# One copy of v's rows for both 64-query blocks of a tile, transposes by block in 64-row tiles, and q, k and v of four pairs on the chip

## The chip, the cores and the metric

The kernel runs on one NeuronCore of one Trainium2 chip. The metric is the device time of one execution in microseconds. A core has a matrix engine (TensorE, PE in the profile, with PEld for its weight loads), a vector engine (VectorE, DVE), an engine for functions of one operand (ScalarE, ACT), a general engine (GpSimd, POOL) and one that mostly issues transfers (SyncE, SP). Each engine runs its own list of instructions in order; they meet at semaphores. Operands lie in SBUF (128 partitions); TensorE writes into PSUM, from where VectorE or ScalarE evacuate.

## What is computed

Attention with a bias that falls with distance, over 2 batches x 8 heads, 768 positions, 64 dimensions. A query sees the 96 positions up to itself and the first 8 positions. Then two MLPs over the 1536 tokens:

```python
scores = q @ k.T / sqrt(64) - slope[head] * dist     # dist clipped for the global keys
scores = where(is_global | is_local, scores, -1e9)   # n_global 8, n_local 96
x = softmax(scores) @ v                              # -> [1536, 512]
h = x @ w_in                                         # 512 -> 1024
solu = h * softmax(h)
x = layernorm(solu) * g_ln @ w_out                   # 1024 -> 512
h = x @ w1                                           # 512 -> 2048
out = leaky(h, alpha) @ w2                           # 2048 -> 512
```

All in 32-bit floats. The MLP matmuls split each operand into a high part and a remainder (hi and lo) and add three products.

## The kernel before

Two heads make a pair; a pair has 6 tiles of 128 queries, a tile two blocks of 64 queries (c = 0, 1), and a step takes 2 tiles (e = 0, 1) of both heads (j = 0, 1). That gives 24 steps, 3 to a pair, 8 pairs. A block of queries sees a window of 168 keys: for block 0 the 96 before the tile, the 8 global ones and its own 64; for block 1 the 32 before, the 8 and all 128. So a tile's 128 partitions (queries) hold two different orders of keys.

Step m goes through the engines like this, and every engine takes its part in the order of steps:

- TensorE, `scores(m)`: 8 matmuls of 64 x 64 weights and 168 columns into PSUM (a pair's first step waits for `glob_ready`).
- VectorE, `maxes`: adds the bias table and takes the row maximum, four times a step.
- ScalarE, `exps`: four exponentials with row sums, into `pr`. Behind the last one of a pair it copies the 8 global keys of the next pair into their places (`glob_keys`), for which it waits for q and k of that pair.
- VectorE, `inverses`: `den` and its reciprocal. Then `evac_p1` of the step two earlier, and then the maxima of the next step.
- GpSimd, `normalise`: four multiplications of `pr`. Behind some steps it splits a piece of w_in, w_out or x into hi and lo (`IN_AT`, `OUT_AT`, `X_AT` say behind which).
- TensorE, `transposes(m-2)`: the even and the odd keys apart (h = 0, 1), 8 transposes of 128 x 84. ScalarE evacuates h = 0 (`evac_p0`), VectorE h = 1.
- TensorE, `values(m-4)`: 16 matmuls. As the two blocks have their keys in different orders, v is on the chip twice, `vw[0]` and `vw[1]`, with 84 rows each (two keys a row).

TensorE's order within a step is `scores(m)`, `values(m-4)`, `transposes(m-2)`. At step 22 it begins the first MLP (`up`), for which it needs w_in whole and both splits of the first 256 tokens of x; scores 23, the last transposes and values stand between pieces of `up`.

SyncE issues all loads in one order by hand. q, k and v are held for two pairs: the load of q and k of pair u waits for the scores of pair u-2, that of v for its values; parts of w_in and w_out stand between them.

The lines that matter: 479 scores, 491 transposes, 510 values, 555 `up`, 698 the exponentials, 706 and 1002 the two evacuations, 726 the copy of the global keys, 986 the maxima, 994 `den`, 407 the normalisation, 362 and 365 the two halves of a split (cast, subtraction), 250 to 265 the loads.

## Time and profile before

| | |
|---|---|
| time, median of 3 runs | 518.51 us (518.43 to 518.87) |
| the profiled execution | 519.25 us, of which the span is 517.4 us |
| TensorE busy | 491.3 us (95%) |
| VectorE, ScalarE, GpSimd busy | 259.9, 142.2, 184.5 us |
| attention, first scores to first `up` | 11.2 to 97.1 us |
| its instructions on TensorE | scores 384 records, transposes 192, values 768 |
| 16 DMA engines busy | 30.40 MB, mean 59 GB/s, nearly all before 130 us and in single bursts behind |

An fp32 matmul leaves two records in the trace, a transpose one. Records overlap, so the time of a group is read from the start of one to the start of the next. A row of the timeline has the start in us, the length in us, engine, line, operation, operands, the count that it merges, and in brackets the idle time before it with what ended it. "issue" there is a wait for nothing that the profile shows.

### The profile page before, as it was taken

The page shows a single profiled execution, that of the slowest core. Times are in us where ns is not written, and L with a number is a line of the kernel's source. Part 1 is how long each engine was busy: PE and PEld are TensorE (multiplying, and loading weights), DVE is VectorE, ACT ScalarE, POOL GpSimd, SP SyncE. Part 2 cuts the span into 40 slices and gives each one's busy share as a digit, 9 for nine tenths or more (in the row PEclk, how much of TensorE's full clock was granted, in tenths as well). Part 3 has the DMA queues.
Part 4 walks back from the last instruction along what each step waited for, and adds up shares of the span by engine and source line. Part 5 has one row for each costly group of instructions (what it writes and reads, how often), then busy time and mean ns, then how long its engine had stood idle before and what let it go on. Part 6 is the DMA issues. An engine that isn't in the chain of part 4 may idle for free.

```text
span 517.4 us, 8913 instructions
## 1 busy us (share of the span) xinstructions
PE 491.3 (95%) x3480; PEld 418.2 (81%) x3480; DVE 259.9 (50%) x690; ACT 142.2 (27%) x362; POOL 184.5 (36%) x261
## 2 busy tenths in 40 slices
PE   4587989999999999999999999999999999999997
PEld 4366767888989898998988888888888888888885
DVE  3576676676867566666254443433433434334331
ACT  1665656634242341423110010121100102101002
POOL 4567577599999202112399900000000000000000
PEclk8697897999999999999999999999999999999999
DMA  2997687306000000026200000002000002000002
GB/s 65 286 209 192 178 224 198 79 1 245 1 1 2 1 0 1 1 93 236 79 0 1 0 1 0 1 3 78 1 1 1 0 2 81 1 0 1 0 0 82
DMA packets 18223, 30.40 MB, mean 59 GB/s; under 512 B 1920, under 2 KB 8832, under 8 KB 18176
## 3 DMA queue, kind: packets, MB, share of 16 engines
q1 hardware_dynamic: 17216, 29.38, 19.4%
q8 instruction: 30, 0.49, 0.4%
q10 hardware_dynamic: 960, 0.39, 0.3%
q14 instruction: 17, 0.14, 0.1%
HBM read 26.62 MB, written 3.15 MB: 58 GB/s over the span
## 4 chain that ended last, share of the span: by engine, by line
PE 84%; DVE 5%; issue 4%; ACT 3%; DMA 2%; SPq 1%; DVEq 0%; ACTq 0%
PE bank L669 25%; PE bank L651 25%; PE bank L555 12%; PE bank L582 11%; PE bank L491 3%; PE bank L510 3%; PE bank L479 3%; ACT pr L698 2%; PE bank L567 2%; DMA kT<-in_k 1%; DVE den L994 1%; DMA lim_i<-in_n_global 1%; DVE pT L1002 1%; DVE stats L1048 1%; DVE solu L1041 1%
## 5 line engine op out<-in xcount | busy, mean ns | idle before, releaser
L1128 DVE TENSOR_SCALAR gw<-bank,acol 128x512 f32<-128x512 f32 x48 | 36.0, 750 | 158.5 <-PE bank L651 158.5
L847 ACT ACTIVATE gh<-gw 128x512 fp32r<-128x512 f32 x48 | 30.4, 633 | 216.3 <-DVE gw L1130 216.3
L651 PE MATMUL bank<-xh,w1h 128*128 128x512 f32 x192 | 74.9, 390 | 0.0
L651 PE MATMUL bank<-xh,w1l 128*128 128x512 f32 x192 | 74.7, 389 | 0.0
L651 PE MATMUL bank<-xl,w1h 128*128 128x512 f32 x192 | 74.7, 389 | 0.0
L669 PE MATMUL bank<-w2h,gh 128*128 128x512 f32 x192 | 74.7, 389 | 0.0
L669 PE MATMUL bank<-w2l,gh 128*128 128x512 f32 x192 | 74.7, 389 | 0.0
L669 PE MATMUL bank<-w2h,gl 128*128 128x512 f32 x192 | 74.7, 389 | 0.0
L582 PE MATMUL bank<-lnh,woh 128*128 128x256 f32 x192 | 54.4, 283 | 0.2 <-issue 0.2
L582 PE MATMUL bank<-lnh,wol 128*128 128x256 f32 x192 | 54.3, 283 | 0.0
L582 PE MATMUL bank<-lnl,woh 128*128 128x256 f32 x192 | 54.3, 283 | 0.0
L407 POOL TENSOR_SCALAR pr<-pr,inv 128x168 f32<-128x168 f32 x96 | 39.7, 432 | 36.9 <-DVE inv L997 36.9
L698 ACT ACTIVATE pr<-sb,nmx 128x168 f32<-128x168 f32 x96 | 40.6, 423 | 40.2 <-DVE nmx L986 37.7
L669 PEld LDWEIGHTS bank<-w2l,gh 128*128 128x128 f32 x192 | 36.0, 188 | 7.6
L651 PEld LDWEIGHTS bank<-xh,w1h 128*128 128x128 f32 x192 | 36.1, 188 | 7.4
L669 PEld LDWEIGHTS bank<-w2h,gh 128*128 128x128 f32 x192 | 36.0, 188 | 7.5
L651 PEld LDWEIGHTS bank<-xh,w1l 128*128 128x128 f32 x192 | 36.0, 188 | 7.5
L651 PEld LDWEIGHTS bank<-xl,w1h 128*128 128x128 f32 x192 | 36.0, 188 | 7.4
L669 PEld LDWEIGHTS bank<-w2h,gl 128*128 128x128 f32 x192 | 36.0, 188 | 7.4
L479 PE MATMUL bank<-kT,qT 64*64 64x168 f32 x384 | 23.3, 370 | 16.0 <-issue 11.6
L582 PEld LDWEIGHTS bank<-lnh,woh 128*128 128x128 f32 x192 | 36.8, 192 | 0.8 <-issue 0.6
L362 POOL CAST xh<-x_or_spare 128x512 fp32r<-128x512 f32 x24 | 15.2, 633 | 61.9 <-ACT x_or_spare L797 61.9
(100 smaller groups left out, 843.2 us busy)
## 6 DMA issues: line engine op xcount, KB each, us to landing
w_raw<-in_moe_w_in SPq DMA_DIRECT2D x4, 1024.0 KB, 7.0
w_raw<-in_moe_w_out SPq DMA_DIRECT2D x4, 1024.0 KB, 10.2
vw<-in_v SPq DMA_DIRECT2D x8, 384.0 KB
out<-ostg SPq DMA_DIRECT2D x12, 256.0 KB, 2.1
qT<-in_q SPq DMA_DIRECT2D x7, 384.0 KB, 4.7
kT<-in_k SPq DMA_DIRECT2D x7, 384.0 KB, 6.0
wi_raw<-in_moe_w_in SPq DMA_DIRECT2D x4, 512.0 KB, 8.3
wo_raw<-in_moe_w_out SPq DMA_DIRECT2D x4, 512.0 KB, 5.7
```

The source lines that it names most:

```text
L362: nc.gpsimd.tensor_copy(hi, raw).then_inc(whi_done, 1)
L407: last = nc.gpsimd.tensor_scalar(p, p, inv[:, m % 2, 2 * e + j:2 * e + j + 1], 1.0, ALU.mult, ALU.mult)
L479: last = nc.tensor.matmul(sps(m, e, j)[HALF * c:HALF * (c + 1), :], qT[dims, par, P * i + HALF * c:P * i + HALF * (c + 1)], kT[dims, par, ...
L491: last = nc.tensor.transpose(ptps[h][0:ROWS, e, j, :], pr[:, (2 * m + e) % PR, j, h:WIN:2], ident[:, :])
L510: last = nc.tensor.matmul(ops[m % 2][D * j:D * (j + 1), e, cols], vw[c][0:ROWS, par, i, j, D * h:D * (h + 1)], pT[0:ROWS, m % 2, e, j, col ...
L555: last = nc.tensor.matmul(hps[t][:, 512 * n:512 * (n + 1)], x, w[:, kk, 512 * n:512 * (n + 1)], start=(kk == 0 and x is hi and w is wih), ...
L582: last = nc.tensor.matmul(x2ps[m // 2][:, GT * n:GT * (n + 1)], w[:, kk, P * m:P * (m + 1)], y[:, kk, :], start=(kk == 0 and w is woh and ...
L651: last = nc.tensor.matmul(gps[n % 4], w[:, q, kk, P * c:P * (c + 1)], x, start=(kk == 0 and w is w1h and x is hi), stop=(kk == KD - 1 and ...
L669: last = nc.tensor.matmul(ops2[t], y[n % GRING][:, P * t:P * (t + 1)], w[:, f, :], start=(f == 0 and y is gh and w is w2h), stop=(f == K2 ...
L698: last = nc.scalar.activation(pr[:, n % PR, j, :], sb[:, n % RING, j, :], ACT.Exp, bias=nmx[:, n % RING, j:j + 1], scale=-1.0, accum_out=r ...
L847: nc.scalar.activation(gh[n % GRING][:, :], gw[:, n % 2, :], ACT.Copy).then_inc(gh_ready, 1)
L1128: nc.vector.tensor_scalar(dst, src, 0.0, acol[:, f:f + 1], ALU.min, ALU.mult).then_inc(gneg_done, 1)
```

## The change

- v is on the chip once, 116 rows a tile: 48 rows of the 96 positions before, 4 global rows, all 64 rows of the tile. Three DMAs a pair bring it instead of six.
- For that, each block's window of probabilities is transposed on its own, into 116 rows in one common order of keys. Block 1's keys begin 64 places later in this order than block 0's, so `pr` has 64 zeros ahead of each window and behind the last one, and a block's transpose reads 232 places from where its zeros begin or its window begins. There are 16 transposes a step, each of 64 rows with a 64 x 64 identity, block 0 on rows 0 to 63 of the array and block 1 on rows 64 to 127, each into its own PSUM bank. One semaphore (`t_done`) at the end replaces the two (`t0_done` behind the first four, `t1_done`).
- The evacuations take a block each (not h): ScalarE block 0, VectorE block 1, 116 rows, 512 elements a partition as before.
- `values` does 8 matmuls of 128 columns instead of 16 of 64.
- q, k and v are held for four pairs (`DEEP`), and their loads wait for the pair four earlier. q and k of pair 1 are issued ahead of v of pair 0, whose load no longer waits for `zeros_ready`. The four parts of w_in go out behind v of pairs 2 to 5, all of w_out behind v of pair 7.
- GpSimd splits w_in behind steps 7 to 18 instead of 2 to 15, x behind 19 and 21 instead of 18 and 20, and all eight pieces of w_out behind attention (one was at step 17).
- Buffers move: `pr` to where w1's high part will lie, `pT` in one piece to the place of `pr`, and others; GpSimd clears the new zeros at the start.

```diff
-    ROWS = WIN // 2
+    ROWS = (BEFORE[0] + GLOB + P) // 2
+    SHIFT = (BEFORE[0] - BEFORE[1]) // 2
+
+    ZEROS = 2 * SHIFT
+    PLACE = ZEROS + WIN
+    DEEP = 4
     RING = 4
...
-        qT = at("qT", M2 + 12288, [P, 2, S])
-        sb = at("sb", M2 + 18432, [P, RING, 2, WIN])
...
-        vw = [at(f"vw{c}", M2 + 32768 + 12288 * c, [P, 2, TILES, 2, P]) for c in range(2)]
-        pT0 = at("pT0", M1 + 45056, [P, 2, 2, 2, P])
...
+        qT = at("qT", M2 + 12288, [P, DEEP, S])
+        sb = at("sb", M2 + 57344, [P, RING, 2, WIN])
+        vw = at("vw", M2 + 32768, [P, DEEP, TILES, 2, P])
+        pr = at("pr", M2, [P, 2 * PR * PLACE + ZEROS])
+
+        pT = at("pT", XH + 16384, [P, 2, 2, 2, 2, P])
...
-        pr = at("pr", XH + 16384, [P, PR, 2, WIN])
...
-        pT1 = at("pT1", WK + 20480, [P, 2, 2, 2, P])
...
-        ptps = [banks[1][:, h, :].rearrange("p (e j n) -> p e j n", e=2, j=2) for h in range(2)]
+        ptps = [banks[1][:, c, :].rearrange("p (e j h n) -> p e j h n", e=2, j=2, h=2) for c in range(2)]
...
-        t0_done, t1_done, p0_evac, p1_evac = sem("t0_done"), sem("t1_done"), sem("p0_evac"), sem("p1_evac")
+        t_done, p0_evac, p1_evac = sem("t_done"), sem("p0_evac"), sem("p1_evac")
...
+        def window(n, j):
+
+            at0 = PLACE * (2 * (n % PR) + j) + ZEROS
+            return pr[:, at0:at0 + WIN]
...
             def load_qk(u):
-                par = u % 2
-
-                wait(sp, s_done, PER_PAIR * (u - 1))
+                par = u % DEEP
+
+                wait(sp, s_done, PER_PAIR * (u - DEEP + 1))
                 sp.dma_start(qT[:, par, :], q[u, :, :]).then_inc(qk_in[par], 16)
                 sp.dma_start(regions(u)[:, :, GLOB:REG], k[u, :, :].rearrange("p (t n) -> p t n", n=P))\
                   .then_inc(qk_in[par], 16)
...
-                par = u % 2
-
-                wait(sp, pv_done, PER_PAIR * (u - 1))
+                par = u % DEEP
+
+                wait(sp, pv_done, PER_PAIR * (u - DEEP + 1))
                 vu = v[u, :, :, :, :]
-                glob = vu[0:GLOB // 2, 0:1, :, :].to_broadcast([GLOB // 2, TILES, 2, P])
-                for dst, before, cur in zip(vw, BEFORE, (HALF, P)):
-                    r = before // 2
-                    sp.dma_start(dst[0:r, par, 1:TILES, :, :], vu[HALF - r:HALF, 0:TILES - 1, :, :])\
-                      .then_inc(v_in[par], 16)
-                    sp.dma_start(dst[r:r + GLOB // 2, par, :, :, :], glob).then_inc(v_in[par], 16)
-                    sp.dma_start(dst[r + GLOB // 2:ROWS, par, :, :, :], vu[0:cur // 2, :, :, :])\
-                      .then_inc(v_in[par], 16)
+                r = BEFORE[0] // 2
+                sp.dma_start(vw[0:r, par, 1:TILES, :, :], vu[HALF - r:HALF, 0:TILES - 1, :, :])\
+                  .then_inc(v_in[par], 16)
+                sp.dma_start(vw[r:r + GLOB // 2, par, :, :, :],
+                             vu[0:GLOB // 2, 0:1, :, :].to_broadcast([GLOB // 2, TILES, 2, P])).then_inc(v_in[par], 16)
+                sp.dma_start(vw[r + GLOB // 2:ROWS, par, :, :, :], vu).then_inc(v_in[par], 16)
...
             sp.wait_ge(s_done, 1)
-            sp.wait_ge(zeros_ready, 1)
+            load_qk(1)
             load_v(0)
-            load_qk(1)
             sp.dma_start(gcol[:, :], g_ln).then_inc(vec_in, 16)
             sp.dma_start(acol[:, :], alpha).then_inc(vec_in, 16)
-            load_weights(wi_raw, w_in, wi_in, 0)
-            for u in range(PAIRS - 1):
-                if u + 2 < PAIRS:
-                    load_qk(u + 2)
-                if u + 1 < PARTS:
-                    load_weights(wi_raw, w_in, wi_in, u + 1)
-                else:
-                    load_weights(wo_raw, w_out, wo_in, u + 1 - PARTS)
-                load_v(u + 1)
+            for u in range(1, PAIRS):
+                if u + 1 < PAIRS:
+                    load_qk(u + 1)
+                load_v(u)
+                if 2 <= u < 2 + PARTS:
+                    load_weights(wi_raw, w_in, wi_in, u - 2)
+            for n in range(PARTS):
+                load_weights(wo_raw, w_out, wo_in, n)
...
-            for par in range(2):
-                for dst, before in zip(vw, BEFORE):
-                    last = nc.gpsimd.memset(dst[0:before // 2, par, 0, :, :], 0.0)
+            nc.gpsimd.memset(vw[0:BEFORE[0] // 2, :, 0, :, :], 0.0)
+
+            for n in range(2 * PR + 1):
+                last = nc.gpsimd.memset(pr[:, PLACE * n:PLACE * n + ZEROS], 0.0)
             last.then_inc(zeros_ready, 1)
...
-                        p = pr[:, (2 * m + e) % PR, j, :]
+                        p = window(2 * m + e, j)
...
-            IN_AT = {2: 0, 4: 1, 6: 2, 8: 3, 10: 4, 12: 5, 14: 6, 15: 7}
-            OUT_AT = {17: 0}
-            X_AT = {18: 0, 20: 1}
+            IN_AT = {7: 0, 9: 1, 10: 2, 12: 3, 13: 4, 15: 5, 16: 6, 18: 7}
+            X_AT = {19: 0, 21: 1}
             for m in range(STEPS):
                 normalise(m)
                 if m in IN_AT:
                     split_in(IN_AT[m])
-                if m in OUT_AT:
-                    split_out(OUT_AT[m])
...
-            for n in range(len(OUT_AT), K1):
+            for n in range(K1):
                 split_out(n)
...
                 pe.wait_ge(pn_ready, m + 1)
                 wait(pe, p0_evac, m)
                 wait(pe, p1_evac, m)
-                for h, done in enumerate((t0_done, t1_done)):
-                    for e in range(2):
-                        for j in range(2):
-                            last = nc.tensor.transpose(ptps[h][0:ROWS, e, j, :], pr[:, (2 * m + e) % PR, j, h:WIN:2],
-                                                       ident[:, :])
-                    last.then_inc(done, 1)
+                for e in range(2):
+                    for j in range(2):
+                        at0 = PLACE * (2 * ((2 * m + e) % PR) + j)
+                        for h in range(2):
+                            for c in range(2):
+
+                                rows = slice(HALF * c, HALF * (c + 1))
+                                first = at0 + h + (ZEROS if c == 0 else 0)
+                                last = nc.tensor.transpose(ptps[c][0:ROWS, e, j, h, :],
+                                                           pr[rows, first:first + 2 * ROWS - 1:2], ident[rows, rows])
+                last.then_inc(t_done, 1)
...
-                    pe.wait_ge(v_in[par], 96 * (u // 2 + 1))
+                    pe.wait_ge(v_in[par], 48 * (u // DEEP + 1))
...
                 for e in range(2):
                     i = (2 * m + e) % TILES
-                    for c in range(2):
-                        cols = slice(HALF * c, HALF * (c + 1))
-                        for h, pT in enumerate((pT0, pT1)):
-                            for j in range(2):
-                                last = nc.tensor.matmul(ops[m % 2][D * j:D * (j + 1), e, cols],
-                                                        vw[c][0:ROWS, par, i, j, D * h:D * (h + 1)],
-                                                        pT[0:ROWS, m % 2, e, j, cols], start=(h == 0), stop=(h == 1))
+                    for h in range(2):
+                        for j in range(2):
+                            last = nc.tensor.matmul(ops[m % 2][D * j:D * (j + 1), e, :],
+                                                    vw[0:ROWS, par, i, j, D * h:D * (h + 1)],
+                                                    pT[0:ROWS, m % 2, e, j, h, :], start=(h == 0), stop=(h == 1))
                 last.then_inc(pv_done, 1)
...
-                wait(act, t1_done, n // 2 - 2)
...
-                    last = nc.scalar.activation(pr[:, n % PR, j, :], sb[:, n % RING, j, :], ACT.Exp,
+                    last = nc.scalar.activation(window(n, j), sb[:, n % RING, j, :], ACT.Exp,
...
-                act.wait_ge(t0_done, m + 1)
-                nc.scalar.activation(pT0[0:ROWS, m % 2, :, :, :], ptps[0][0:ROWS, :, :, :], ACT.Copy).then_inc(p0_evac, 1)
+                act.wait_ge(t_done, m + 1)
+                nc.scalar.activation(pT[0:ROWS, m % 2, :, :, :, 0:HALF], ptps[0][0:ROWS, :, :, :, :], ACT.Copy)\
+                    .then_inc(p0_evac, 1)
...
-                dve.wait_ge(t1_done, m + 1)
-                nc.vector.tensor_copy(pT1[0:ROWS, m % 2, :, :, :], ptps[1][0:ROWS, :, :, :]).then_inc(p1_evac, 1)
+                dve.wait_ge(t_done, m + 1)
+                nc.vector.tensor_copy(pT[0:ROWS, m % 2, :, :, :, HALF:P], ptps[1][0:ROWS, :, :, :, :])\
+                    .then_inc(p1_evac, 1)
```

## Rows read from the trace of the kernel before

**Rows 1.** busy time by stretch: us, busy us of each engine (instructions), clock, DMA share, GB/s

```profile
11.10:97.10 86.00, 70.42 (x1143) 57.08 (x1144) 58.00 (x273) 50.84 (x206) 57.38 (x111) 0.84 0.76 201
...
97.10:130.40 33.30, 33.28 (x315) 27.31 (x313) 21.59 (x62) 14.38 (x34) 27.14 (x37) 1.00 0.32 107
```

**Rows 2.** the waits, whole execution: us in total, times, longest

```profile
ACT kT L726 <- DMA kT<-in_k: 1.2, 1, 1.2
```

**Rows 3.** ScalarE's timeline across a change of pair

```profile
58.22 0.23 ACT L726 ACTIVATE kT<-kT 128x48 f32<-128x48 f32 x1
```

**Rows 4.** VectorE's timeline: den of steps 2, 4, 5, 6, 9, 11 to 14 and 21

```profile
20.76 0.17 DVE L994 TENSOR_SCALAR den<-rsum 128x4 f32<-128x4 f32 x1 [1.09 <-ACT pr L698]
...
29.07 0.17 DVE L994 TENSOR_SCALAR den<-rsum 128x4 f32<-128x4 f32 x1 [0.81 <-ACT pr L698]
...
33.16 0.81 DVE L994 TENSOR_SCALAR den<-rsum 128x4 f32<-128x4 f32 x1 [0.81 <-ACT pr L698]
...
36.93 0.17 DVE L994 TENSOR_SCALAR den<-rsum 128x4 f32<-128x4 f32 x1 [0.81 <-ACT pr L698]
...
48.29 0.49 DVE L994 TENSOR_SCALAR den<-rsum 128x4 f32<-128x4 f32 x1
...
58.35 0.17 DVE L994 TENSOR_SCALAR den<-rsum 128x4 f32<-128x4 f32 x1 [0.59 <-ACT pr L698]
...
61.66 0.17 DVE L994 TENSOR_SCALAR den<-rsum 128x4 f32<-128x4 f32 x1 [0.58 <-ACT pr L698]
...
64.79 0.84 DVE L994 TENSOR_SCALAR den<-rsum 128x4 f32<-128x4 f32 x1 [0.82 <-ACT pr L698]
...
68.59 0.17 DVE L994 TENSOR_SCALAR den<-rsum 128x4 f32<-128x4 f32 x1 [0.82 <-ACT pr L698]
...
94.68 0.67 DVE L994 TENSOR_SCALAR den<-rsum 128x4 f32<-128x4 f32 x1 [0.57 <-ACT pr L698]
```

**Rows 5.** GpSimd's timeline: the subtraction of the split behind step 12

```profile
64.33 1.27 POOL L365 TENSOR_TENSOR wil<-wi_raw,wih 128x512 fp32r<-128x512 f32 x1
```

**Rows 6.** TensorE's timeline: pieces of attention, and the first `up`

```profile
11.19 2.52 PE L479 MATMUL bank<-kT,qT 64*64 64x168 f32 x32 [5.27 <-issue]
...
45.01 0.80 PE L479 MATMUL bank<-kT,qT 64*64 64x168 f32 x16 [2.09 <-issue]
...
49.52 1.40 PE L479 MATMUL bank<-kT,qT 64*64 64x168 f32 x16
...
52.76 1.94 PE L491 MATMUL bank<-ident,pr 128*84 128x128 f32 x8
...
54.63 1.40 PE L479 MATMUL bank<-kT,qT 64*64 64x168 f32 x16
...
58.55 0.80 PE L479 MATMUL bank<-kT,qT 64*64 64x168 f32 x16 [0.40 <-issue]
...
59.28 1.15 PE L510 MATMUL bank<-pT,vw 84*64 84x64 f32 x32
...
60.36 1.11 PE L491 MATMUL bank<-ident,pr 128*84 128x128 f32 x8
...
61.40 0.80 PE L479 MATMUL bank<-kT,qT 64*64 64x168 f32 x16
...
68.79 0.80 PE L479 MATMUL bank<-kT,qT 64*64 64x168 f32 x16 [1.13 <-issue]
...
79.53 1.14 PE L479 MATMUL bank<-kT,qT 64*64 64x168 f32 x16 [1.13 <-issue]
...
97.13 0.71 PE L555 MATMUL bank<-wih,xh 128*128 128x512 f32 x2
```

**Rows 7.** busy time by stretch, columns as in Rows 1

```profile
45.60:56.00 10.40, 10.40 (x122) 8.03 (x114) 5.45 (x25) 4.75 (x18) 6.74 (x15) 0.51 0.45 113
...
79.80:86.70 6.90, 6.90 (x90) 5.32 (x84) 4.62 (x20) 2.92 (x12) 6.32 (x13) 0.51 0.59 161
```

**Rows 8.** line 491, weight loads of the transposes: ns shortest/median/longest

```profile
L491 PEld LDWEIGHTS bank<-ident,pr x192: 154/156/196, 17.0 to 112.3; 128*84 128x84 f32 x192
```

More of the change, by code:

```diff
@@ L200, in attention_then_two_mlps @@
         first_in = [sem(f"first_in{m}") for m in range(PER_PAIR)]
-        qk_in = [sem("qk_in0"), sem("qk_in1")]
-        v_in = [sem("v_in0"), sem("v_in1")]
+        qk_in = [sem(f"qk_in{n}") for n in range(DEEP)]
+        v_in = [sem(f"v_in{n}") for n in range(DEEP)]
         wi_in, wo_in, w1_in, w2_in = ([sem(f"{w}_in{n}") for n in range(PARTS)] for w in ("wi", "wo", "w1", "w2"))
@@ L375, in split_out @@
                     pool.wait_ge(vec_in, 32)
-                if n == 6:
-                    pool.wait_ge(pv_done, STEPS)
                 pool.wait_ge(wo_in[n * PARTS // K1], 16)
@@ L461, in scores @@
                 u, i0 = divmod(2 * m, TILES)
-                par = u % 2
+                par = u % DEEP
                 if u == 0:
@@ L693, in exps @@
             def exps(n):
-                wait(act, t1_done, n // 2 - 2)
+                wait(act, t_done, n // 2 - 2)
                 for j in range(2):
                     act.wait_ge(max_done, 2 * n + j + 1)
-                    last = nc.scalar.activation(pr[:, n % PR, j, :], sb[:, n % RING, j, :], ACT.Exp,
+                    last = nc.scalar.activation(window(n, j), sb[:, n % RING, j, :], ACT.Exp,
                                                 bias=nmx[:, n % RING, j:j + 1], scale=-1.0,
@@ L724, in glob_keys @@
                 else:
-                    act.wait_ge(qk_in[u % 2], 32 * ((u + 1) // 2))
+                    act.wait_ge(qk_in[u % DEEP], 32 * ((u if u % DEEP == 0 else u + DEEP) // DEEP))
                 nc.scalar.activation(regions(u)[:, :, 0:GLOB],
```

21 lines of the change are left out of this document (10 added, 11 removed).

## The prediction

> **What bounds the kernel now.** I read the stretches first [rows 1]: from 11.1 us, where the scores begin, to 97.1 us attention runs with PE busy 70.42 of 86.00 us at a mean granted clock of 0.84; behind 97.1 us PE is full at 1.00 (33.28 of 33.30 us), so all after that is a fixed length of TensorE work. The change can therefore act in three places: when the first MLP matmul starts, how much attention work is left behind it, and whether the clock stays up there.
>
> What paces the 86 us? Not the transfers: `glob_keys`, the only consumer through which a late q or k shows, waited for a DMA of k once in pairs 1 to 7, for 1.2 us [rows 2], and no wait on v or v_in is among the waits of PE. At a change of pair the glob copy has no idle time ahead of it (its row shows none in brackets [rows 3]) and comes directly behind the exponentials of step 11, whose den starts at 58.35 [rows 4]: ScalarE's order holds the next scores, not their data.
>
> The pace is a loop through two engines. I follow the start of `den` of step m, called d(m) [rows 4]; d(m) waits for exponential 2m+1, and the next step's biased maxima come behind den, inverse and the evacuation of pT1 on VectorE. A plain step takes 64.79 - 61.66 = 3.13 us. A step across a change of pair takes 61.66 - 58.35 = 3.31 (ScalarE's glob copy, then scores, before the maxima). A den that lies under GpSimd's subtraction of a split (64.33 to 65.60 us [rows 5]) lasts until it ends, 0.84 instead of 0.17, and the step that follows takes 68.59 - 64.79 = 3.80: +0.67 for a split; across a change of pair only 36.93 - 33.16 = 3.77, +0.46. The step with a `bias_of` takes 33.16 - 29.07 = 4.09, +0.96. PE needs less at full clock [rows 6]: scores 0.73, values 1.08, transposes 1.04 (differences of starts from 58.55 to 61.40), 2.85 a step. Only at 1.2 GHz is PE the bound: 54.63 - 49.52 = 5.11 us a step. That level stands at 45.6 to 56.0 and 79.8 to 86.7 us (0.51 in both [rows 7]), the first after PE had stood idle 2.09 us, the second after 1.13 us [rows 6], though another 1.13 us at 68.79 was followed by no fall; d(9) to d(11) then took 58.35 - 48.29 = 10.06 us.
>
> **The change, part by part.**
>
> Loads of q, k, v four pairs deep. This removes the 1.2 us wait of pair 1, as k goes out ahead of v; the other six pairs had none to remove. v is issued with 3 DMAs instead of 6 and 0.66 MB a pair instead of 0.97 (from the shapes of the slices); SP waits less for s_done and pv_done, and no longer for zeros_ready. The first w_in part is now behind three pairs of q, k (0.79 MB each) and three of v: 4.9 MB with itself, 24 us at the 201 GB/s of attention [rows 1], so about 39 us; its first use, behind the normalisation of step 7, is at d(7) + 2.0 = 40.3 in the sum below. Covered by about 1 us; late by 3 us it would hold one normalisation, which transposes two steps later absorb. Price 0, at most +3. The w_out parts go out behind the last v, some 20 us before their use.
>
> GpSimd's zeroing grows from 5 to 15 memsets before zeros_ready. PE's first scores start at 11.19 after 5.27 us of "issue" [rows 6], so some us are free; price 0.
>
> Values: 8 matmuls of 128 columns instead of 16 of 64. Per column of a record, values cost 1.08 us / (32 x 64) = 0.53 ns, transposes 1.04 / (8 x 128) = 1.02, scores 0.73 / (16 x 168) = 0.27 [rows 6]: one stream, two and four beside each other, as many as there are tiles, and short records cost no more a column than long ones. So 16 records of 128 columns take what 32 of 64 took: -0.04 us a step for some gaps; bounds 0 and, if the number of instructions were what costs, -0.54.
>
> Transposes: 16 with 64 moving and 116 stationary columns, for 8 with 128 and 84. The moving columns stay 1024. Lower bound: two tiles stream beside each other, 0.54. Upper: the wider weight loads come one by one and nothing hides them, 16 x 155 ns [rows 8] = 2.48. The nearest row is the 84-column load, hidden in steps of 130 ns. A pair of tiles so takes 68 ns by its streams, and 130 x 116 / 84 = 180 if that load only just fitted. I take 112, nearer to the streams, as no row shows a load as the bound: 8 pairs, 0.9. At 1.2 GHz, where the old transposes took 54.63 - 52.76 = 1.87, about 1.0 if streams halve. The Trainium skill (TensorEngine Tiling (Array Packing), Key Properties) says that different tiles load weights and multiply in parallel; the scores' 0.27 ns agrees for 64 x 64 tiles. By it alone the lower bound would hold, and the sum would come out 1.1 us shorter (three transposes behind the first MLP matmul).
>
> Both evacuations keep 512 elements a partition; ScalarE's now waits for all 16 transposes, which end over 1 us before its turn. Price 0; at 1.2 GHz up to +0.5.
>
> Splits. None of w_in's eight comes before step 7 or right ahead of a change of pair; X moves from 18 and 20 to 19 and 21, w_out's first behind attention. So nine dens up to d(20) are blocked: 8, 10, 11, 13, 14, 16, 17, 19, 20; four are followed by a plain step, five by a change of pair. The eighth w_out split behind the loop (its subtraction, cast and product, some 2.7 us) falls in the stretch up to 130.4 us, of which GpSimd had 33.30 - 27.14 = 6.2 us free [rows 1] and `down` takes it last of eight. Price 0; uncovered it would cost at most its 2.7 us.
>
> Sum from d(2) = 20.76, which nothing of this touches, to d(21): 7 x 3.31 + 12 x 3.13 + 4 x 0.67 + 5 x 0.46 + 2 x 0.96 + 0.6 (step 3's scores at 1.2 GHz as before, 1.40 for 0.80) = 68.2, so d(21) = 89.0 against 94.68: -5.7. This supposes that the clock stays up. At the step with bias 3 PE stands idle from the end of the transposes, d(7) + 2.1, to the scores, d(8) + 0.2, that is 2.2 us: as long as before its first fall. I take one fall there. Its price: two steps in 10.06 instead of 3.13 + 3.80, +3.1; if transposes at that clock halve, 1.8 less, +1.3; I take +1.8.
>
> The first MLP matmul waits for both splits of x group 0. Before, it started at 97.13, d(21) + 2.45, held by PE's own queue. Now the second split follows the normalisation of step 21: the subtraction was over 65.60 - 61.66 = 3.94 after its den [rows 4, 5], so the matmul comes at d(21) + 4.0. Behind it on PE stand scores 23 and all the rest: +1.55, nothing gives it back. Behind that point five values lose 0.2 and three transposes 0.4.
>
> Total -5.7 + 1.8 + 1.55 - 0.6 = -2.95. The profiled execution took 519.25 (span 517.4, 1.8 around), 0.74 above the median 518.51; so 516.3 against it, 515.6 as a median.
>
> **Rivals.** (a) The clock never falls in attention, and tiles run fully in parallel: -4.75 to -5.9, 513.8 to 512.6. For: the transfer wait goes. Against: idle gaps grow as PE's work shrinks. (b) The two row halves share one path for weights, some 100 ns each, 1.7 us a step: 3.5 on PE is still under the mean step of the sum (3.59), so it costs behind the first MLP matmul, 3 x 0.8 more, and in fallen steps: -0.6 to +0.8, 517.9 to 519.3.
> (c) Slower: the wait at the first MLP matmul leaves PE idle from d(21) + 2.1 to + 4.0, 1.9 us, and the clock falls there, where PE is the bound. A stretch of 6.9 to 10.4 us at 0.51 [rows 7] then costs 3.4 to 5.2: +0.5 to +2.2, taken +1.4, 519.9. It decides as soon as over 2.95 us of full-clock work is lost there. For: 2.09 us did it once; against: 1.13 us at 68.79 did not, and 1.9 lies between. The Trainium skill (TensorE: Matmul & The Clock Gate, HAM oscillation) has waits between bursts throw the clock back each time, and the 0.51 rows agree.
> (d) Slower: weights of the narrow tiles load unhidden, 2.48 us. Above 1.8 us a step PE passes the loop; 4.25 a step over 18 steps ends d(21) at about 101, and three transposes follow: +11, 529. Against: 84-column loads ran hidden beside matmuls of the same rows (155 ns each in steps of 130 [rows 6, 8]).
> (e) It does not do what its words suggest: four pairs on chip remove one wait. That is in the forecast.
>
> **Chances.** Forecast 0.43 (514.4 to 517.2), (a) 0.18, (b) 0.12, (c) 0.20 with its milder forms, (d) 0.05, w_in late 0.02. A difference under 0.2% (1.0 us) can't be told from none here. Faster: forecast, (a) and a third of (b): 0.65; same: 0.17, from (b) and the mild (c); slower: 0.18. The range 512.8 to 519.6 leaves out the far ends of (a), (c) and (d).
>
> **What would show it.** glob of pair 1 directly behind the exponentials at 20.6; d to d 3.13, 3.31, 3.80 in the same places; no wait for v or w_in; transposes about 0.9 us a step at full clock (0.54, 1.7 or 2.5 for the rivals); one stretch at half clock around d(9); the first MLP matmul 4.0 behind d(21), released by xl. Wrong: d(21) not near 91, or a clock below 1 behind the first MLP matmul.

## The result, and the profile after

The changed kernel took 520.81 us (median of 20 runs, 518.73 to 524.45), the kernel before in the same series 517.65 (20 runs): ratio 1.0057, 95% interval 1.0039 to 1.0074. It is slower by about 0.6%, where 0.6% faster was forecast. The profiled execution took 524.45 us, span 522.7; that is 3.6 us above the median.

First the page of the changed kernel: the granted clock and the DMA share over the span, in 40 slices of 13 us.

```profile
PEclk8579888899999999999999999999999999999999
DMA  2799954004200000008200000002000002000002
```

Attention is slices 2 to 8. The transfers are at "9" in slices 3 to 5 and at "0" by slice 8: everything is asked for early. The same kernel by stretch, columns as in [rows 1]:

```profile
13.80:100.70 86.90, 66.72 (x1008) 53.41 (x1009) 57.70 (x275) 52.59 (x212) 53.85 (x108) 0.83 0.76 175
50.90:54.40 3.50, 0.45 (x6) 0.29 (x4) 1.99 (x9) 1.78 (x8) 3.08 (x6) 1.00 1.03 200
62.70:65.70 3.00, 0.02 (x2) 0.06 (x3) 1.51 (x9) 1.78 (x8) 2.90 (x6) 1.00 1.08 252
100.70:104.20 3.50, 3.48 (x9) 2.82 (x10) 0.70 (x2) 0.00 (x0) 1.54 (x4) 0.57 0.01 2
```

Against [rows 1], PE's busy time in attention fell by 3.7 us, but attention is not shorter (86.90 for 86.00). In two stretches of 3 us PE does almost nothing while the DMA engines are full, and behind the first `up`, where 1.00 was read before, the clock is 0.57 for 3.5 us. PE's timeline there:

```profile
50.92 0.43 PE L496 MATMUL bank<-ident,pr 64*116 64x64 f32 x4
54.43 0.87 PE L496 MATMUL bank<-ident,pr 64*116 64x64 f32 x12 [3.08 <-issue]
55.23 0.80 PE L479 MATMUL bank<-kT,qT 64*64 64x168 f32 x16
...
57.86 1.14 PE L496 MATMUL bank<-ident,pr 64*116 64x64 f32 x16
58.93 0.99 PE L479 MATMUL bank<-kT,qT 64*64 64x168 f32 x16
...
61.88 0.80 PE L479 MATMUL bank<-kT,qT 64*64 64x168 f32 x16
65.68 0.55 PE L513 MATMUL bank<-pT,vw 116*64 116x128 f32 x6 [3.00 <-issue]
...
97.77 1.08 PE L496 MATMUL bank<-ident,pr 64*116 64x64 f32 x16
100.72 1.19 PE L558 MATMUL bank<-wih,xh 128*128 128x512 f32 x2 [1.86 <-POOL xl L371]
```

The first long wait stands inside one step's transposes, after 4 of 16, where no semaphore is waited for. The second stands ahead of a step's values (the view ends after 6 of their 16), whose v had landed at 49.7 us. The DMA queues of those two waits, with packets, MB and the time of the packets as a share of the 16 engines' time:

```profile
q1 hardware_dynamic: 198, 0.58, 98.1%
q8 instruction: 1, 0.02, 2.7%
...
q1 hardware_dynamic: 606, 0.76, 104.8%
q8 instruction: 1, 0.02, 2.5%
```

In each there is one packet of the instruction queue among a full data queue (it lasted from 51.6 to 52.9 and from 63.2 to 64.4 us), and PE goes on 1.3 to 1.5 us behind its end. SyncE's own issue shows how full the queues are; that of v stands still for 5 us, where the kernel before had no issue over 1.5 us in attention:

```profile
30.12 5.10 SPq L269 DMA_DIRECT2D vw<-in_v  x1
...
39.36 5.23 SPq L269 DMA_DIRECT2D vw<-in_v  x1
...
48.26 5.48 SPq L269 DMA_DIRECT2D vw<-in_v  x1
```

At the start, GpSimd and VectorE (den rows answer to [rows 4]):

```profile
4.47 0.95 POOL L355 MEMSET vw<- 48x1024 f32 x1
5.37 1.18 POOL L358 MEMSET pr<- 128x64 f32 x13
6.51 0.76 POOL L361 IOTA g_key_i<- 128x768 int32 x1
```

```profile
5.93 1.37 DVE L882 CAST lim_f<-lim_i 128x4 f32<-128x4 int32 x1 [5.93 <-DMA lim_i<-in_n_global]
...
23.75 0.17 DVE L998 TENSOR_SCALAR den<-rsum 128x4 f32<-128x4 f32 x1 [1.09 <-ACT pr L701]
...
96.65 0.17 DVE L998 TENSOR_SCALAR den<-rsum 128x4 f32<-128x4 f32 x1 [0.81 <-ACT pr L701]
```

d(2) is 2.99 us later than in [rows 4], d(21) still 1.97. The cast of n_global lasts until the iota is over (7.27 us); where n_global lands with that iota all but over (e3 and e12 below), it takes 0.17.

This table sums all profiles, with the starts of den as in the prediction; "behind" is the span less the first `up`, and the half clock, in us, is counted from 30 us to the first `up`, as 2 x (1 - granted clock) x length. A profile is of one execution, and not always of a middling one: those of the changed kernel, e0 (after again), e1, e2, e5 and e10 are the slowest of their runs, those of e3, e8 and e13 the fastest.

| kernel | d(0) | d(2) | d(2) to d(21) | first up - d(21) | behind | half clock | median (runs) | ratio, interval |
|---|---|---|---|---|---|---|---|---|
| forecast | | 20.76 | 70.0 | 4.0 | 419.7 | | 515.6 | |
| before | 14.95 | 20.76 | 73.9 | 2.45 | 420.3 | 17.5 | 517.65 (20) | |
| before again | 16.59 | 22.39 | 72.1 | 2.44 | 420.3 | 10.7 | 519.02 (1) | |
| after | 17.94 | 23.75 | 72.9 | 4.07 | 422.0 | 14.1 | 520.81 (20) | 1.0057, 1.0039-1.0074 |
| after again | 17.93 | 23.74 | 70.0 | 4.07 | 423.4 | 10.8 | 520.91 (12) | 1.0039, 1.0019-1.0059 |
| e1 paced | 17.87 | 23.68 | 70.8 | 4.08 | 422.2 | 16.4 | 519.62 (12) | 1.0042, 1.0021-1.0064 |
| e2 x early | 17.92 | 23.73 | 72.7 | 3.14 | 420.5 | 16.7 | 520.69 (12) | 1.0037, 1.0014-1.0059 |
| e3 zeros late | 16.82 | 22.63 | 69.5 | 4.07 | 420.5 | 13.2 | 519.91 (12) | 1.0037, 1.0017-1.0057 |
| e4 three | 16.75 | 22.56 | 69.0 | 4.16 | 420.5 | 10.5 | 518.03 (12) | 0.9990, 0.9977-1.0004 |
| e5 glob early | 16.71 | 22.52 | 67.2 | 2.80 | 420.6 | 0 | 514.82 (6) | 0.9929, 0.9909-0.9948 |
| e6 backlog | 17.89 | 23.70 | 69.0 | 4.07 | 422.0 | 6.7 | 520.58 (1) | |
| e7 neighbouring columns | 17.84 | 23.65 | 70.3 | 4.06 | 419.4 | 24.5 | 519.16 (1) | |
| e8 unpaced | 16.71 | 22.52 | 67.8 | 2.79 | 420.5 | 3.8 | 516.32 (12) | 0.9968, 0.9942-0.9995 |
| e9 paced, small pieces | 17.87 | 23.68 | 69.2 | 4.06 | 422.8 | 10.7 | 521.56 (1) | |
| e10 small splits | 16.74 | 22.55 | 63.4 | 2.79 | 420.5 | 0 | 510.53 (6) | 0.9839, 0.9808-0.9870 |
| e11 before, glob | 16.64 | 24.89 | 67.5 | 2.63 | 420.4 | 3.9 | 517.11 (12) | 0.9978, 0.9957-1.0000 |
| e13 before, both | 16.87 | 25.18 | 63.2 | 2.62 | 420.3 | 0 | 514.40 (6) | 0.9934, 0.9914-0.9955 |

### The profile page after: what moved, and what is told of

It is laid out like the page before. It is cut to its first block, busy times and chain, and to the rows that moved or that the text cites. A ratio compares the mean times of both kernels' runs of the same rounds, so it can differ in the third digit from the quotient of the medians.

```text
span 522.7 us, 8513 instructions
## 1 busy us (share of the span) xinstructions
PE 489.2 (94%) x3288; PEld 415.2 (79%) x3288; DVE 259.8 (50%) x690; ACT 142.2 (27%) x362; POOL 184.4 (35%) x271
## 4 chain that ended last, share of the span: by engine, by line
PE 85%; issue 5%; DVE 4%; ACT 2%; DMA 2%; POOL 1%; SPq 0%; DVEq 0%; ACTq 0%
PE bank L672 25%; PE bank L654 24%; PE bank L558 12%; PE bank L585 11%; PE bank L513 4%; PE bank L496 3%; PE bank L479 3%; PE bank L570 2%; ACT pr L701 1%; DMA kT<-in_k 1%; DMA lim_i<-in_n_global 1%; DVE stats L1053 0%; DVE solu L1046 0%; DVE den L998 0%; ACT eb L780 0%
## 5 line engine op out<-in xcount | busy, mean ns | idle before, releaser
L410 POOL TENSOR_SCALAR pr<-pr,inv 128x168 f32<-128x168 f32 x96 | 38.7, 422 | 45.0 <-DVE inv L1001 45.0
L654 PEld LDWEIGHTS bank<-xh,w1h 128*128 128x128 f32 x192 | 36.1, 188 | 7.4
L654 PEld LDWEIGHTS bank<-xl,w1h 128*128 128x128 f32 x192 | 36.1, 188 | 7.4
L672 PEld LDWEIGHTS bank<-w2h,gl 128*128 128x128 f32 x192 | 36.1, 188 | 7.4
L585 PEld LDWEIGHTS bank<-lnl,woh 128*128 128x128 f32 x192 | 36.8, 192 | 0.2
## 6 DMA issues: line engine op xcount, KB each, us to landing
qT<-in_q SPq DMA_DIRECT2D x7, 384.0 KB, 10.8
```

Of the source, the lines that this page charges most:

```text
L410: last = nc.gpsimd.tensor_scalar(p, p, inv[:, m % 2, 2 * e + j:2 * e + j + 1], 1.0, ALU.mult, ALU.mult)
L585: last = nc.tensor.matmul(x2ps[m // 2][:, GT * n:GT * (n + 1)], w[:, kk, P * m:P * (m + 1)], y[:, kk, :], start=(kk == 0 and w is woh and ...
L654: last = nc.tensor.matmul(gps[n % 4], w[:, q, kk, P * c:P * (c + 1)], x, start=(kk == 0 and w is w1h and x is hi), stop=(kk == KD - 1 and ...
L672: last = nc.tensor.matmul(ops2[t], y[n % GRING][:, P * t:P * (t + 1)], w[:, f, :], start=(f == 0 and y is gh and w is w2h), stop=(f == K2 ...
```

## The experiments

**The changed kernel and the kernel before once more** (no edit).

> The changed kernel once more, to see which of its losses recur. Theory 1 (full data queues hold up the fetch of TensorE's instructions): again two waits of TensorE of 2.5 to 3.5 us put down to issue, one within a step's transposes near 51 us and one before a step's values near 63 us, each ended by a packet of the instruction queue; again about 1.9 us of waiting for x's second split before the first up product, and a half-clock stretch of some 3 us behind it; time 1.003 to 1.008 of the kernel before. Rival (the waits belong to that one execution): no wait of over 1 us put down to issue between 20 and 95 us, and a ratio of 0.993 to 0.999. For the start: if the 3.0 us by which the first den came late were the late landing of n_global alone, they fall to 1.2 or less in an execution where it lands at 4.1.

> The kernel before once more, for a second profile: the sum was made on one execution in which n_global landed at 4.11 us and the clock was at half for 16.7 us of the attention. If that execution was like most, n_global lands near 4.1, the first den stands near 15, and the stretch from the third den to the last but two takes 73 to 75 us again. Rival (it began early and ran slow in attention): n_global lands near 5.9, the first den stands at 16.4 to 16.8, and that stretch takes 69 to 72.5 us.

The changed kernel showed one long wait, not two (2.48 us, before the same values as the second one above), the 1.86 us for xl, and 6.2 us at half clock behind it. So such waits belong to no single execution, but neither their count nor their length is fixed. From d(2) to d(21) this execution took 69.99 us. The start came late again. Of the kernel before, VectorE's first operation and first den:

```profile
5.89 0.17 DVE L878 CAST lim_f<-lim_i 128x4 f32<-128x4 int32 x1 [5.89 <-DMA lim_i<-in_n_global]
...
16.59 0.17 DVE L994 TENSOR_SCALAR den<-rsum 128x4 f32<-128x4 f32 x1 [1.09 <-ACT pr L698]
```

The rival held: n_global landed at 5.89 (5.95 and 5.91 in the two other profiles with the old start, 5.87 to 6.12 with the new one), and only in the execution of the forecast at 4.11. So 1.3 us of the late start is the change's, 1.6 to 1.8 is not; and that execution's attention was 1.8 us slower than this one.

**e1: the loads paced as before.**

```diff
-                wait(sp, s_done, PER_PAIR * (u - DEEP + 1))
+                wait(sp, s_done, PER_PAIR * (u - 1))
...
-                wait(sp, pv_done, PER_PAIR * (u - DEEP + 1))
+                wait(sp, pv_done, PER_PAIR * (u - 1))
...
+                if u - 1 < PARTS:
+                    load_weights(wi_raw, w_in, wi_in, u - 1)
                 load_v(u)
-                if 2 <= u < 2 + PARTS:
-                    load_weights(wi_raw, w_in, wi_in, u - 2)
```

> Only the pacing of the loads is put back: a pair's q, k and v are asked for when the pair two before is done, and w_in's parts go out from the first pair on, as in the kernel before; the buffers stay four deep. Theory 1: the loads no longer stand on the queues together, q lands in about 5 us instead of 11, both 3 us waits of TensorE put down to issue shrink below 1 us, and the time falls by 3 to 6 us against the changed kernel: ratio to before 0.993 to 0.999. Rival 2 (the waits come from where the program's instruction blocks end, whatever is on the queues): both stay at 3 us and the ratio stays at 1.003 to 1.008.

The long waits inside steps are gone: from 24 us to the first `up`, PE waits over 1 us only at pairs' first scores. But the median fell by 1.3 us (519.62 for 520.91 in the same series), not by 3 to 6, and the ratio did not move. In the profiled execution, 2.9 us above that median, the clock was at half for 16.4 us, at 34.5 to 38.9 and 68.7 to 74.5 among others; that this took back what the waits gave is likely and not shown. The mechanism was seen, its price was not.

**e2: x one step earlier on GpSimd. e3: the gaps of p zeroed later.**

```diff
-            IN_AT = {7: 0, 9: 1, 10: 2, 12: 3, 13: 4, 15: 5, 16: 6, 18: 7}
-            X_AT = {19: 0, 21: 1}
+            IN_AT = {7: 0, 9: 1, 10: 2, 12: 3, 13: 4, 15: 5, 16: 6, 17: 7}
+            X_AT = {18: 0, 20: 1}
```

```diff
+            pool.wait_ge(bias_made, 1)
             for n in range(2 * PR + 1):
                 last = nc.gpsimd.memset(pr[:, PLACE * n:PLACE * n + ZEROS], 0.0)
-            last.then_inc(zeros_ready, 1)
+            last.then_inc(gaps_ready, 1)
```

(In e3 this loop stands behind the two iotas, and the first transposes wait for gaps_ready.)

> Only GpSimd's list is changed: w_in's last half is split after step 17 instead of 18, and x's two halves after steps 18 and 20 instead of 19 and 21, as before the change. Theory 1: the first up product no longer waits for xl, it starts 2.2 to 2.6 us behind the last but two den instead of 4.07, and with the pause gone the clock does not fall behind it (granted 0.95 or more from the first up on, instead of 0.57 for 3.5 us): 1.6 to 3.2 us less, ratio to before 0.999 to 1.003. Rival 3 (the pause is not what the clock falls for, or w_in's last half lands too late for its new place): the first up starts 3.5 us or more behind that den, or the clock falls all the same, and less than 1 us is won.

> Only the 13 small fills of p's gaps move: GpSimd does them after VectorE has made the bias, so they no longer stand ahead of the two iotas and beside VectorE's first operations. Theory 4 (GpSimd's fills and iotas hold up VectorE's first operations): the cast of lim takes 0.17 to 0.45 us instead of 1.37, and the first den comes up to 1.2 us earlier than in the changed kernel, ratio to before 1.001 to 1.007. Rival 5 (the start is late for the landing of n_global alone, which differs by 1.8 us between executions): the cast is short but the first den moves only with the landing, and the time does not change by more than 0.4 us.

e2's first `up`, and the stretch behind it:

```profile
99.56 0.73 PE L558 MATMUL bank<-wih,xh 128*128 128x512 f32 x2
```

```profile
99.56:104.00 4.44, 4.44 (x44) 3.41 (x44) 1.54 (x8) 0.97 (x4) 1.55 (x4) 1.00 0.01 2
```

No wait stands there, the clock is 1.00, and "behind" is 420.5, near the 420.3 before the change. The first `up` came 3.14 us behind d(21), not 2.2 to 2.6, and the median fell by 0.2 us only, not by 1.6 to 3.2, so on the time the rival held. In attention the profiled execution still had a wait of 2.62 us, at the same 4 of 16 transposes, and 16.7 us at half clock. e3's cast and first den:

```profile
6.09 0.17 DVE L884 CAST lim_f<-lim_i 128x4 f32<-128x4 int32 x1 [6.09 <-DMA lim_i<-in_n_global]
...
16.82 0.17 DVE L1000 TENSOR_SCALAR den<-rsum 128x4 f32<-128x4 f32 x1 [1.09 <-ACT pr L703]
```

With n_global landing even later, the first den is 1.1 us earlier, level with the old start. That is theory 4. The ratios of e1, e2 and e3 alone can't be told from that of the changed kernel.

**e4: the three together.**

> The three edits together: loads paced as before the change, w_in's last half and x one step earlier on GpSimd, p's gaps filled after the bias. Theory 1 (three losses that add up: GpSimd's fills at the start, the late fetch of TensorE's instructions, the pause ahead of the first up product with the half clock behind it): first den near 16.8, no wait of TensorE over 1.3 us put down to issue between 36 and 95 us, the first up product 2.2 to 3.2 us behind the last but two den, granted clock 0.95 or more behind it; 3 to 5 us less than the changed kernel, ratio to before 0.993 to 0.999. Rival 6 (in the stretch of attention the clock takes back what the waits gave: with the loads paced the stretch from the third den to the last but two took 70.8 us with no long wait, against 70.0 with one of 2.5 us): that stretch takes 70.5 us or more, and the ratio is 0.999 to 1.002.

2.9 us less than the changed kernel, level with the kernel before: just short of the 3 to 5 us of theory 1. It is not rival 6 either, as d(2) to d(21) took 69.0 us. Start and attention came as theory 1 has them. The first `up` did not: it came 4.16 us behind d(21) instead of 2.2 to 3.2, as the clock fell ahead of it (0.50 from 88 to 94 us) with no wait there but the 1.11 us at a pair's first scores.

**e5: in addition the next pair's global key columns one step earlier. e8: the same without the pacing.**

```diff
-                if m % PER_PAIR == PER_PAIR - 1 and m + 1 < STEPS:
-                    glob_keys((m + 1) // PER_PAIR)
+                if m % PER_PAIR == PER_PAIR - 2 and m + 2 < STEPS:
+                    glob_keys((m + 2) // PER_PAIR)
```

> The three edits and one more: ScalarE copies the next pair's global key columns one step earlier, ahead of the exps of the pair's last step instead of behind them. Theory (a pair's first scores wait 1.1 us for that copy, and the steps there take 3.80 us instead of 3.13): the waits of 1.12 us put down to issue at the pairs' first scores fall below 0.5 us, these steps take 3.1 to 3.4 us, and since TensorE pauses less the clock falls less often; 2.5 to 4.5 us less than with the three edits alone, ratio to before 0.986 to 0.994. Rival (ScalarE is full in every step, so that the copy only moves the wait by one step): the step ahead grows by what the pair's first step loses, and the time stays within 0.8 us of that with the three edits.

> The kernel with four edits (514.82 us), less the first: q, k and v are again asked for as far ahead as the buffers allow, all else stays. Theory 1 (data asked for in one go holds up the fetch of TensorE's instructions): a wait of TensorE of 1.5 us or more put down to issue comes back between 30 and 66 us in the middle of a step, which no kernel with paced loads showed (four profiles) and four of five with unpaced ones did; 1.5 to 5 us slower than the kernel with four edits, ratio to before 0.995 to 1.002. Rival 2 (the waits come from the place of the instructions in the program, which the other edits moved): no such wait, and a ratio of 0.991 to 0.995.

e5 beats both kernels. The waits at the pairs' first scores are gone and the clock stays at 1.00 from 30 us to the first `up` and behind it, but most 3.80 us steps stay: the reason given for them was wrong. Two neighbouring steps of e5, GpSimd, ScalarE's copy and VectorE:

```profile
68.22 0.17 DVE L1000 TENSOR_SCALAR den<-rsum 128x4 f32<-128x4 f32 x1 [0.82 <-ACT pr L703]
...
70.90 1.27 POOL L371 TENSOR_TENSOR wil<-wi_raw,wih 128x512 fp32r<-128x512 f32 x1
...
71.23 0.23 ACT L732 ACTIVATE kT<-kT 128x48 f32<-128x48 f32 x1
71.36 0.84 DVE L1000 TENSOR_SCALAR den<-rsum 128x4 f32<-128x4 f32 x1 [0.82 <-ACT pr L703]
```

The den at 71.36 ends with the subtraction (72.17), as in [rows 4, 5]. What e5 won over e4 (3.1 us of span) is 0.8 at step 3 and 2.3 between d(20) and the first `up`, where e4's clock was at half.

Without the pacing a long wait is back, inside one step's values, as e3 had it at the same instruction (1.82 us at 32.70). PE of e8, then SyncE:

```profile
29.66 0.87 PE L515 MATMUL bank<-pT,vw 116*64 116x128 f32 x11
32.24 0.54 PE L515 MATMUL bank<-pT,vw 116*64 116x128 f32 x5 [1.71 <-issue]
```

```profile
25.66 4.72 SPq L269 DMA_DIRECT2D vw<-in_v  x1
```

An instruction packet ended at 30.67, 1.6 us before PE went on. Five of six profiles with unpaced loads have such a wait, none of the six paced ones of the changed kernel. They stand at few, fixed instructions, which speaks for rival 2 in part: the program may set where such a wait can stand, and the loads whether it comes. In the five, the data queue was at 98 to 112% from the packet's start to the end of the wait. One profile with the paced loads of the kernel before shows a short one too: in e13 PE stood still inside a step's values, 1.5 us behind the end of a packet (33.02 us), and there the data queue was at 38%.

```profile
34.54 0.57 PE L511 MATMUL bank<-pT,vw 84*64 84x64 f32 x13 [1.11 <-issue]
```

So full queues are not the only way to such a wait. e8's median is 1.5 us above e5's, and its runs spread over 4.6 us instead of 0.3.

**e6 and e9: the loads paced, and other data put on the queues.**

```diff
+                if u == 2:
+                    for n in range(PARTS):
+                        load_weights(wo_raw, w_out, wo_in, n)
```

```diff
+                if u in (2, 3):
+                    wait(sp, spare_in, 64 * (u - 2))
+                    for n in range(4):
+                        sp.dma_start(wo_raw[:, 0:TILES, P * n:P * (n + 1)],
+                                     k[n, :, :].rearrange("p (t n) -> p t n", n=P)).then_inc(spare_in, 16)
```

> The kernel with the loads paced, and w_out's four parts (2 MB that nobody needs before 100 us) are asked for in one go behind pair 3's q and k, near 32 us, instead of behind the loop. Nothing else changes on any engine. Theory 1 (a fetch of TensorE's instructions stands behind the data on the queues): a wait of TensorE of 1.5 us or more put down to issue comes back between 33 and 52 us, in the middle of a step, with a packet of the instruction queue landing just ahead of its end. Rival 2 (the place of the instructions in the program): none over 1.3 us there but at the pairs' first scores, as with the loads paced alone.

> The kernel with only the loads paced, and eight loads of k's shape (384 KB each, rows of 512 bytes) into w_out's buffer, which nobody reads, four at pair 2 and four at pair 3. After the miss with w_out's parts (2 MB in the larger pieces, fetches of instructions 2.6 and 3.2 us later than with the loads paced alone, no wait) the theory needs queues that stay full for longer. Theory 1: the instruction packets land 3 us or more later than 36.1 and 42.8, and a wait of 1 us or more put down to issue comes back between 33 and 62 us. Rival 9 (only a queue so full that SyncE's own issue stands still, as for v in the changed kernel, holds a fetch up that long): no wait, unless SyncE's issues also take 3 us or more.

Theory 1 missed in both: no wait put down to issue came back. The instruction packets that began at 36.1 and 42.8 us in e1 began at 38.7 and 46.0 in e6, at 39.2 and 49.3 in e9; in the changed kernel at 39.7 and 51.6. So with more data on the queues the packets began later, here by 2.6 to 6.5 us and without a wait of PE; in the changed kernel the second came 8.7 us later. Rival 9 does not settle it, for in e9 SyncE's own issue stood still for 5.7 and 6.3 us, as long as in the changed kernel. In e9 (521.56 us) PE waited 1.88 us at 62.19, but for v. How late a packet may come, and why the unpaced loads delay one more than these did, is open. Shown is that the waits of 1.7 us and more in the middle of a step, put down to issue, go with unpaced loads; the way from the data to the late packet is not.

**e7: transposes from neighbouring columns.**

```diff
-                                                           pr[rows, first:first + 2 * ROWS - 1:2], ident[rows, rows])
+                                                           pr[rows, first:first + ROWS], ident[rows, rows])
```

> The changed kernel with the transposes reading 116 neighbouring columns of p instead of every second one; the output is not the reference's, since keys and rows of v no longer agree. Theory 7 (two transposes of 64 rows side by side take 109 ns because their weights are loaded through one path, by the count of columns): the pairs still start 105 to 112 ns apart at full clock and a step's sixteen take 1.0 us. Rival 8 (the stride of two makes the load slow): the pairs start less than 85 ns apart and a step's sixteen take 0.85 us or less.

Line 496, weight loads and matmuls, ns shortest/median/longest; the changed kernel, then e7:

```profile
L496 PEld LDWEIGHTS bank<-ident,pr x384: 180/203/209, 20.0 to 117.5; 64*116 64x116 f32 x192
L496 PE MATMUL bank<-ident,pr x384: 268/269/371, 20.0 to 117.6; 64*116 64x64 f32 x192
```

```profile
L496 PEld LDWEIGHTS bank<-ident,pr x384: 128/133/220, 19.9 to 112.3; 64*116 64x116 f32 x192
L496 PE MATMUL bank<-ident,pr x384: 216/217/358, 19.9 to 112.4; 64*116 64x64 f32 x192
```

Rival 8 held (519.16 us; this kernel mixes up the keys, so it counts for its times alone): a step's sixteen take 0.67 us instead of 1.08 at full clock, and their pairs follow each other every 57 ns instead of 109. The load of every second column is what sets the pace of the narrow transposes.

**e10: w_in split in sixteen pieces. e11 and e13: the kernel before with the copy earlier, and with both edits.**

```diff
-                kk, cols = n // 2, slice(SPL * (n % 2), SPL * (n % 2 + 1))
+                kk, cols = n // 4, slice(SPL // 2 * (n % 4), SPL // 2 * (n % 4 + 1))
...
-            IN_AT = {7: 0, 9: 1, 10: 2, 12: 3, 13: 4, 15: 5, 16: 6, 17: 7}
+            IN_AT = {4: (0,), 5: (1,), 6: (2,), 7: (3,), 8: (4,), 9: (5,), 10: (6,), 11: (7,), 12: (8,), 13: (9, 10),
+                     14: (11,), 15: (12,), 16: (13, 14), 17: (15,)}
```

> The kernel with four edits (514.82 us), with w_in split by GpSimd in sixteen pieces of 256 columns behind the normalisations of steps 4 to 17 instead of eight pieces of 512 behind steps 7 to 17. Theory 10 (GpSimd's subtraction of 1.27 us stands beside the next step's den, which then takes 0.84 us instead of 0.17, and that alone makes 3.80 us of a step of 3.13): den takes 0.17 in all but the steps with two pieces, the steps at full clock take 3.13 us, and the stretch from the third den to the last but two gets 3 to 5 us shorter: ratio to before 0.983 to 0.988. Rival (the 0.67 us is hidden again, or TensorE pauses elsewhere and the clock falls): less than 1.5 us won.

> The kernel before, with one edit: ScalarE copies the next pair's global key columns one step earlier. It shows what that edit is worth without the change, and gives a second profile of the old start. Theory: with two buffers k lands later in the step before, so that the copy waits at pair 1 as it did (1.2 us), and the waits of 1.13 to 2.1 us at the later pairs' first scores go; 1 to 3 us faster, ratio 0.993 to 0.998. Rival (ScalarE stands for a k that has not landed, and its exps with it): no gain or up to 2 us slower. For the start: theory 4 says that n_global lands near 4.1 us only by chance; then it lands near 5.9 us here too, and the old start loses 1.8 us; if it lands near 4.1 us again, the landing belongs to the change.

> The kernel before with the two edits that made 510.53 us of the changed kernel, the early copy of the global key columns and w_in split in sixteen pieces (steps 3 to 17; w_out's first split stands behind the loop, as in the changed kernel). Theory 11 (at full clock ScalarE, VectorE and GpSimd set the step, so that fewer instructions on TensorE and fewer bytes of v win nothing there; what the change is worth shows only where the clock is at half): 3 to 6 us faster than the kernel before, ratio 0.988 to 0.994, and the four-deep kernel with both edits stays 2 to 4 us ahead, for k's landing at pair 1 and for stretches at half clock with steps over 4.6 us. Rival (the change is worth nothing once both edits are in): ratio 0.981 to 0.987.

Theory 10 held. e10, two steps and the stretch from 29 us to the first `up`; then the same of e13:

```profile
52.08 0.73 POOL L371 TENSOR_TENSOR wil<-wi_raw,wih 128x256 fp32r<-128x256 f32 x1
...
52.76 0.17 DVE L1001 TENSOR_SCALAR den<-rsum 128x4 f32<-128x4 f32 x1 [0.82 <-ACT pr L704]
...
55.88 0.17 DVE L1001 TENSOR_SCALAR den<-rsum 128x4 f32<-128x4 f32 x1 [0.81 <-ACT pr L704]
...
29.00:88.70 59.70, 51.40 (x866) 41.85 (x864) 45.23 (x219) 40.56 (x163) 49.67 (x108) 1.00 0.60 165
```

```profile
52.67 0.17 DVE L995 TENSOR_SCALAR den<-rsum 128x4 f32<-128x4 f32 x1 [0.81 <-ACT pr L699]
...
55.80 0.17 DVE L995 TENSOR_SCALAR den<-rsum 128x4 f32<-128x4 f32 x1 [0.81 <-ACT pr L699]
...
31.00:90.90 59.90, 52.81 (x1015) 43.86 (x1016) 45.16 (x219) 41.16 (x167) 49.68 (x107) 1.00 0.87 221
```

A piece of 256 columns is over before the next den, so that most steps take 3.13 us, changes of pair included, and 510.53 us is the best time of the study. e13 says what the change itself is worth at full clock: from d(2) to d(21) old and new kernel take 63.2 and 63.4 us, the same steps of 3.13, though PE is busy 1.4 us less. What is left of e10's lead in these two profiles (2.1 us of span) is k of pair 1, for which PE waits 2.68 us in the old load order:

```profile
23.58 1.40 PE L480 MATMUL bank<-kT,qT 64*64 64x168 f32 x16 [2.68 <-DMA kT<-in_k]
```

By medians the lead is 3.9 us (514.40 for 510.53), as theory 11 has it; the profiled execution of e13 lies 1.3 us under its median, that of e10 0.5 us above, and what lengthened e13's other executions is not shown. e11 won 0.9 us, at the low end and hardly clear of noise (ratio up to 1.0000); with k landing late its copy waited at pair 1.

## Why the prediction was wrong

Against the median the forecast was 5.2 us too low (520.81 for 515.6), against the profiled execution, 8.2. By its own steps, on that profile:

- Start, +3.0. "d(2) = 20.76, which nothing of this touches" and "GpSimd's zeroing ... so some us are free; price 0" failed: the 5.27 us of "issue" [rows 6] are no slack. PE waits there for `route`, which VectorE works out from n_global. In all sixteen profiles the first scores start 4.4 to 5.1 us and d(0) 8.9 to 9.3 us behind the end of its cast (8.78, 13.81 and 17.94 in the changed kernel), and GpSimd's longer list holds up the first operation of that chain (e3: 1.1 us back). The Trainium skill (SBUF — State Buffer, Who interferes with whom) has GpSimd and VectorE, where VectorE is in a two-port mode, block each other for a whole instruction. The blocking agrees, but here the cast stood through more than one, the rest of the zeroing and the iota (1.37 us). The remaining 1.6 to 1.8 us were an early landing in the one execution taken as base.
- Attention, +2.9 (72.9 for 70.0). The loop was right to a microsecond where PE is not held up: 69.0 in e4 and e6. "Loads of q, k, v four pairs deep ... Price 0, at most +3" failed: it asked whether data comes late and not what else is on the queues. PE stood still for 3.08 and 3.00 us behind two late instruction packets in that execution, for 2.48 behind one in the next. The length of such a wait is not its price: that next execution took 69.99 us, just what the forecast has. The Trainium skill (Runtime: NRT & Kernel Launch, Instruction fetch mechanics) has the next block of instructions fetched while the current one runs, which mostly hides it; here it was not hidden.
- "I take one fall there" for the clock: there were several, shorter ones, 14.1 and 10.8 us in sum in the two profiles; transposes at half clock took 1.07 us (57.86 to 58.93) for the 1.0 assumed.
- The first `up` at d(21) + 4.0: it came at + 4.07, held by xl. Right.
- Behind it, +2.3: rival (c) came true, 3.5 us at 0.57 and in the second execution 6.2 us at half clock; e2 took the wait away and the fall with it. In all five profiles in which PE waits 1.86 or 1.88 us for xl the clock fell there, and in none of those in which it waits 0.91 us or less. The 0.6 us for shorter transposes and values didn't come either (420.5 in e2 against 420.3); in e7, with the quicker loads, "behind" is 419.4.
- Right: no wait for k at pair 1 (step 3 took 3.91 instead of 5.20), none for w_in, den held 0.84 under a split, values hardly cheaper (1.02 for 1.08). Transposes took 1.02 for 0.9, with pairs 109 ns apart for the 112 taken; "no row shows a load as the bound" is what e7 answers.

The sum is 2.99 + 2.87 + 0.07 + 2.31 = 8.2. Part of it lies in the two executions that are compared, one before with an early start and one after that is 3.6 us above its median. Against a second execution of both kernels (517.2 and 521.2 us of span) the change wins 2.1 in attention and loses 1.35 at the start, 1.63 at the wait for xl and 3.1 at half clock behind it. There the forecast (2.95 us won, 4.0 lost) misses by 3.7 behind the first `up`, 1.8 in attention and 1.35 at the start.

## What to carry to other kernels

Fewer instructions on an engine that doesn't set the step win nothing there by themselves (e13): find the two engines whose loop is the step, and what of a third holds them. Loads that may run ahead are better paced: asked for all at once they cost 1.5 us of the median here and most of its steadiness (e8 against e5). Sum a forecast on two profiled executions where the first operations wait for a transfer.

## What the runs showed of the hardware

- Weight loads of 64x116 fp32 took 203 ns from every second column and 133 from neighbouring ones. Two transposes side by side followed the two before them after 109 ns from every second column at full clock, and after 107 at half; from neighbouring ones after 57 at full clock.
- A subtraction of 512 columns on GpSimd (1.27 us) made VectorE's 0.17 us den 0.84; of 256 columns (0.73 us), over in time, it cost nothing.
- The clock fell behind waits as short as 1.1 us (e1 at 68.7, e4 at 87.7), and not behind others of that length. Where the pairs start without such a wait it stayed at 1.00 from 30 us on in e5, e10 and e13; in e8 it fell once (58.6 to 62.0) with no wait over 0.94 us near.
- TensorE stood still in the middle of a step for 1.1 to 3.1 us, put down to issue, in six profiles (twice in the changed kernel, once each in e0, e2, e3, e8 and e13); each time it went on 1.3 to 1.7 us behind the end of a packet of the instruction queue.
